# The 32 largest of 576 scores: two rounds on folded halves of 288, two rounds on 576

**Profile.** The page is one execution under the profiler, slowest core; times in us unless marked ns, Lnnn a source line. Parts: engine busy times, 40 slices in busy tenths (PEclk is TensorE's granted clock), DMA queues, the critical chain, the costliest instruction groups (busy, mean ns, idle before and its releaser), DMA issues.

```text
span 1187.3 us, 23778 instructions
## 1 busy us (share of the span) xinstructions
PE 1134.3 (96%) x8552; PEld 995.0 (84%) x8552; DVE 846.0 (71%) x1679; ACT 727.7 (61%) x1741; POOL 662.9 (56%) x1085
## 2 busy tenths in 40 slices
PE   4668999999999999999999999999999999999997
PEld 2456999999999999999999999988888888888886
DVE  7999999999999999999999991545422223223121
ACT  4888888888888888888888884444322222222221
POOL 3899778877779777779777773012222222222221
PEclk9766999999999999999999999999999999999999
DMA  5340012001021010121100102530020020010000
GB/s 172 101 135 19 14 46 81 17 16 34 22 75 47 15 33 8 32 66 51 33 15 15 33 1 72 196 125 1 1 72 1 1 72 1 0 54 1 1 36 18
DMA packets 53028, 51.34 MB, mean 43 GB/s; under 512 B 9136, under 2 KB 40368, under 8 KB 52912
## 3 DMA queue, kind: packets, MB, share of 16 engines
q1 hardware_dynamic: 52912, 49.83, 14.1%
HBM read 40.37 MB, written 9.44 MB: 42 GB/s over the span
## 4 chain that ended last, share of the span: by engine, by line
PE 90%; POOL 5%; DVE 2%; issue 1%; ACT 0%; DMA 0%; SPq 0%; POOLq 0%
PE ps L542 19%; PE ps L560 17%; PE ps L577 17%; PE ps L598 17%; PE ps L521 7%; PE ps L495 7%; PE ps L506 5%; POOL w_in_lo L905 2%; POOL w_out_lo L905 1%; PE ps L507 1%; DVE best L820 1%; DVE work L829 1%; POOL bias_and_sums L945 1%; POOL scores L950 1%; POOL qT_twice_lo L919 0%
## 5 line engine op out<-in xcount | busy, mean ns | idle before, releaser
L820 DVE MAX8 best<-work 128x8 f32<-128x576 f32 x432 | 310.7, 747 | 0.1
L1000 POOL TENSOR_TENSOR elu_lo<-elu_h,elu_hi 128x512 fp32r<-128x512 f32 x72 | 92.8, 1289 | 357.9 <-ACT elu_hi L632 357.9
L829 DVE MATCH_REPLACE8 work<-best,work 128x576 f32<-128x576 f32 x288 | 214.1, 743 | 0.0
L885 DVE TENSOR_SCALAR exp_h<-exp_h 128x512 f32<-128x512 f32 x72 | 30.8, 428 | 239.9 <-ACT exp_h L773 239.9
L542 PE MATMUL ps<-xT_hi,w_in_hi 128*128 128x256 f32 x576 | 176.9, 307 | 1.8 <-POOL xT_lo L911 1.8
L560 PE MATMUL ps<-gT_hi,w_out_hi 128*128 128x256 f32 x576 | 172.8, 300 | 0.4 <-DVE gT_lo L841 0.4
L773 ACT ACTIVATE exp_h<-ps 128x512 f32<-128x512 f32 x72 | 43.1, 598 | 199.0 <-PE ps L577 199.0
L542 PE MATMUL ps<-xT_lo,w_in_hi 128*128 128x256 f32 x576 | 163.5, 284 | 0.0
L542 PE MATMUL ps<-xT_hi,w_in_lo 128*128 128x256 f32 x576 | 163.3, 283 | 0.0
L560 PE MATMUL ps<-gT_hi,w_out_lo 128*128 128x256 f32 x576 | 162.2, 282 | 0.0
L560 PE MATMUL ps<-gT_lo,w_out_hi 128*128 128x256 f32 x576 | 161.9, 281 | 0.0
(11 more groups left out here) (75 smaller groups left out, 2934.4 us busy)
## 6 DMA issues: line engine op xcount, KB each, us to landing
qT_twice_raw<-qT SPq DMA_DIRECT2D x128, 64.0 KB, 2.2
w_in_raw<-w_in SPq DMA_DIRECT2D x8, 1024.0 KB, 5.4
w_out_raw<-w_out SPq DMA_DIRECT2D x8, 1024.0 KB, 5.4
kT_halves_raw<-kT SPq DMA_DIRECT2D x64, 72.0 KB, 2.3
ffn_yT<-yT_of_tiles SPq DMA_DIRECT2D x18, 256.0 KB, 2.7
v_rows<-v SPq DMA_DIRECT2D x16, 256.0 KB, 2.9
yT_raw<-ffn_yT SPq DMA_DIRECT2D x4, 1024.0 KB, 5.4
out<-out_rows SPq DMA_DIRECT2D x16, 256.0 KB, 2.5
```

Source lines behind the costliest of these rows:

```text
L820: nc.vector.max(best[:, u.t % 3, 1 + n * EIGHT:1 + (n + 1) * EIGHT], src).then_inc(done, 1)
L829: nc.vector.match_replace(wk[:, u.t % 2, :], best[:, u.t % 3, 1 + n * EIGHT:1 + (n + 1) * EIGHT], src, LOWEST).then_inc(chain if n < 2 els ...
L1000: nc.gpsimd.tensor_tensor(g2_lo[:, f % 2, :], g2[:, f % 2, :], g2_hi[:, f % 2, :], ALU.subtract).then_inc(g2_split, 1)
```

**Timings so far.**

- median of 3 executions: 1189.02 us (1187.31 to 1189.31)
- the profiled execution: span 1187.3 us
- PE busy: 1134.3 us (96%)
- DVE busy: 846.0 us (71%)
- ACT busy: 727.7 us (61%)
- POOL busy: 662.9 us (56%)
- chain that ended last: PE 90%, POOL 5%, DVE 2%, issue 1%
- DVE `max` of 128x576: 310.7 us (x432, 747 ns) and 108.7 us (x144, 755 ns)
- DVE `match_replace` in `work`, 128x576: 214.1 us (x288, 743 ns)

**Task.**

```python
def _attn_ref(q, k, v):                       # q, k, v: (4, 8, 576, 64), 0.1 * randn
    scale = 1.0 / np.sqrt(D)
    scores = scale * np.matmul(q, k.transpose(0, 1, 3, 2))
    kth = np.partition(scores, -32, axis=-1)[..., -32:-31]
    scores = np.where(scores >= kth, scores, -1000000000.0)
    scores = scores - np.max(scores, axis=-1, keepdims=True)
    attn = np.exp(scores)
    attn = attn / (np.sum(attn, axis=-1, keepdims=True) + 1e-09)
    return np.matmul(attn, v)

x = attn_out.transpose(0, 2, 1, 3).reshape(2304, 512)
h = x @ moe_w_in                              # 512 x 2048
x = (h - np.tanh(h)) @ moe_w_out              # 2048 x 512
h = x @ moe2_w_in
g = np.where(h > 0.0, h, np.exp(np.minimum(h, 0.0)) - 1.0)
out = g @ moe2_w_out
```

**Modification.** The products and the copy to SBUF stay as they are. VectorE now begins a unit with two `scalar_tensor_tensor`, called folds. Both combine the second half of the row, read from its PSUM bank (`ps[:, 1]`) and scaled by 1/8, with the first half, read from the SBUF copy (`sc[:, 0:288]`). One writes the larger of each pair to the first half of `work`, the other the smaller to its second half. Rounds 1 and 2 search and clear the larger halves alone (288 values); rounds 3 and 4 search all 576. The 32nd value found is then not always the smallest of the 32 in `best`, so GpSimd first takes the smaller of the 16th and the 32nd in an instruction more. TensorE may overwrite the scores' banks only when both folds of the unit before are done, and the order of VectorE's operations changes.

```diff
--- before.py
+++ after.py
@@ -203,7 +203,7 @@
         g_at = at[0]
         gt_hi, gt_lo, gt_raw = place_split("gT", [P, 2, N])
         gt_tanh = place("tanh_h", [P, 2, N], offset=g_at)
-        best = place("best", [P, 3, 1 + TOP])
+        best = place("best", [P, 3, 2 + TOP])
         small = place("bias_and_sums", [P, 11])
         bias = [small[:, 0:2], small[:, 2:4]]
         sums = [small[:, 4:5], small[:, 5:6]]
@@ -254,7 +254,7 @@
         blank_set, ident_set, floor_set, zeros_set, power_set = (
             sem("blank_set"), sem("ident_set"), sem("floor_set"), sem("zeros_set"), sem("power_set"))
         w_high, w_split = sem("w_high"), sem("w_split")
-        scored, copied = sem("scored"), sem("copied")
+        scored, copied, folded, bounded = sem("scored"), sem("copied"), sem("folded"), sem("bounded")
         chain, chain_late = sem("chain"), sem("chain_late")
         biased, cut, exped, summed, inverted, normed = (
             sem("biased"), sem("cut"), sem("exped"), sem("summed"), sem("inverted"), sem("normed"))
@@ -487,6 +487,7 @@
                     pe.wait_ge(k_split, k_split_of[u.batch, 2 * u.pair + 1 if u.tail else u.head] + 1)
                     products = ((q_hi, keys_hi), (q_hi, keys_lo), (q_lo, keys_hi))
                 after(pe, copied, u.t)
+                after(pe, folded, 2 * u.t)
                 parts = ((0, 2 * u.pair), (1, 2 * u.pair + 1)) if u.tail else ((place_, u.head),)
                 terms = [(e, h, l, r) for e, h in parts for l, r in products]
                 for i, (e, h, l, r) in enumerate(terms):
@@ -804,29 +805,39 @@
                 hi, lo, raw = w2_out_piece(c)
                 nc.vector.tensor_tensor(lo, raw, hi, ALU.subtract).then_inc(w2o_split, 1)
 
+            def fold(u, op, half):
+
+                if half == 0:
+                    ve.wait_ge(copied, u.t + 1)
+                nc.vector.scalar_tensor_tensor(out=wk[:, u.t % 2, half * HALF:(half + 1) * HALF], in0=ps[:, 1, 0:HALF],
+                                               scalar=SCALE, in1=sc[:, u.t % SCORES, 0:HALF], op0=ALU.mult, op1=op
+                                               ).then_inc(folded, 1)
+
+            def row(u, n):
+                return wk[:, u.t % 2, 0:HALF] if n < 2 else wk[:, u.t % 2, :]
+
             def top(u, n):
 
-                src = sc[:, u.t % SCORES, :] if n == 0 else wk[:, u.t % 2, :]
                 done = chain if n < 2 else chain_late
                 if n == 0:
-                    ve.wait_ge(copied, u.t + 1)
+                    ve.wait_ge(folded, u.t * 2 + 1)
                     after(ve, biased, u.t - 2)
                 elif n == 1:
                     ve.wait_ge(chain, u.t * 4 + 2)
                 elif n == 2:
                     ve.wait_ge(chain, u.t * 4 + 4)
+                    ve.wait_ge(folded, u.t * 2 + 2)
                 else:
                     ve.wait_ge(chain_late, u.t * 3 + 2)
-                nc.vector.max(best[:, u.t % 3, 1 + n * EIGHT:1 + (n + 1) * EIGHT], src).then_inc(done, 1)
+                nc.vector.max(best[:, u.t % 3, 1 + n * EIGHT:1 + (n + 1) * EIGHT], row(u, n)).then_inc(done, 1)
 
             def drop(u, n):
 
-                src = sc[:, u.t % SCORES, :] if n == 0 else wk[:, u.t % 2, :]
                 if n < 2:
                     ve.wait_ge(chain, u.t * 4 + 2 * n + 1)
                 else:
                     ve.wait_ge(chain_late, u.t * 3 + 1)
-                nc.vector.match_replace(wk[:, u.t % 2, :], best[:, u.t % 3, 1 + n * EIGHT:1 + (n + 1) * EIGHT], src,
+                nc.vector.match_replace(row(u, n), best[:, u.t % 3, 1 + n * EIGHT:1 + (n + 1) * EIGHT], row(u, n),
                                         LOWEST).then_inc(chain if n < 2 else chain_late, 1)
 
             def difference(i):
@@ -846,18 +857,20 @@
             for s in range(-1, LAST + 1):
                 new, old = unit(s), unit(s - 1)
                 if new:
-                    top(new, 0)
+                    fold(new, ALU.max, 0)
+                    fold(new, ALU.min, 1)
                 if old:
                     top(old, 2)
                 if new:
-                    drop(new, 0)
+                    top(new, 0)
                 if old:
                     drop(old, 2)
                 if new:
-                    top(new, 1)
+                    drop(new, 0)
                 if old:
                     top(old, 3)
                 if new:
+                    top(new, 1)
                     drop(new, 1)
                 if h_in.get(s - 1, -1) >= EARLY:
                     g_low_part(h_in[s - 1])
@@ -930,9 +943,12 @@
             def biases(u):
 
                 po.wait_ge(chain_late, u.t * 3 + 3)
+                nc.gpsimd.tensor_scalar(best[:, u.t % 3, TOP + 1:TOP + 2], best[:, u.t % 3, TOP:TOP + 1],
+                                        best[:, u.t % 3, TOP // 2:TOP // 2 + 1], LOWEST, ALU.min, ALU.max).then_inc(bounded, 1)
+                po.wait_ge(bounded, u.t + 1)
                 after(po, exped, u.t - 1)
-                nc.gpsimd.tensor_tensor(bias[u.t % 2], best[:, u.t % 3, 0:TOP + 1:TOP],
-                                        best[:, u.t % 3, TOP:0:1 - TOP], ALU.subtract).then_inc(biased, 1)
+                nc.gpsimd.tensor_tensor(bias[u.t % 2], best[:, u.t % 3, 0:TOP + 2:TOP + 1],
+                                        best[:, u.t % 3, TOP + 1:0:-TOP], ALU.subtract).then_inc(biased, 1)
 
             def sum_eps(u):
                 i = u.t % 2
```

**Predicted.** Before about 120 us VectorE and GpSimd were taken to share the limit, after it TensorE. Gains of 2 us (first five units), 2 us (next 18) and 0 (the rest) sum to 4 us: 1185.0 us, range 1175.0 to 1194.0.

**Outcome.** Slower: a run takes 1.1% more time than it did.

The changed kernel takes 1201.14 us (median of 4, 1200.97 to 1202.25) against 1189.09 us (1187.31 to 1189.31), a ratio of 1.0109 with a 95% interval of 1.0095 to 1.0123. It is 12 us slower, though VectorE is busy 44 us less.

What follows compares the result with a forecast made beforehand.

Steps and rivals of the forecast that it cites:

- the price of that instruction: GpSimd, each unit: one more one-column instruction, priced at 0.22 us, or 0.3 us with its wait.
- the 18 units that split weights: The 18 units after the first five: gain between 0 and 0.2 us each, 2 us in all, GpSimd setting the pace.
- The strongest case against: GpSimd's extra 0.3 us in 18 units plus TensorE stalls, 5 + 6 us less 2, about 1198 us; slower had chance 0.2.
- TensorE's wait for the folds: Before new scores, in the case for slower: TensorE stalls 0.05 us in each of 120 units, 6 us.
- VectorE's saving: VectorE's chain per unit: four instructions on 288 values take away 1.2 us, two folds return 0.8; net 0.4 of 4.8 us.
- The first five units: Units ahead of the weight splitting: should gain 5 x 0.4 = 2 us from VectorE's shorter chain.
- The long stretch after 120 us: From about 120 us to the last unit: TensorE full, so a shorter VectorE chain brings 0 to 2 us, summed as 0.

**Why the prediction was wrong.**

**The main cause.** The change puts one more small instruction per unit on GpSimd, and in the slots in which GpSimd splits the weights, and in those in which it splits the next batch's keys, it sets the pace. Put alone into the kernel before, the instruction (the minimum of the 16th and the 32nd value) made it 1202.5 us, 1.24% slower; taken out of the changed kernel it left 1188.4 us, as fast as before. The 12 us are this instruction: 8.5 us over 16 units of weight splitting, 0.53 us each, of which the next unit makes good 0.9 us, and the rest in three later steps of 0.9, 1.7 and 2.1 us, each where GpSimd splits the keys of the next batch.

**The step that failed** is the price of that instruction and the balance drawn with it. The prediction priced it at "0.22 us or 0.3 with its wait" and then let the 18 units that split weights still gain "between 0 and 0.2 us each". From the start of the reciprocal to the start of the normalisation GpSimd takes 1.29 us where it took 0.70 us: 0.59 us for an instruction of 0.26 us busy time. The prediction had read GpSimd as 97% busy there and said that it "now sets the pace"; with that, any addition to it is a loss in full, whatever VectorE saves. Its gain of 2 us for these units contradicts its own reading of the profile. That VectorE was also almost full (29.56 of 30 us) hid this: the two were close to each other, GpSimd the slower. The kernel before, relieved of one other small instruction on GpSimd (the adding of 1e-9 to the row sums), took 1184.7 us, 0.25% faster; with VectorE's chain shortened by the folds and GpSimd's work as before it took 1188.4 us, no faster.

**The strongest case against** was right in kind and too small. It gave GpSimd 5 us (0.3 us in 18 units), and TensorE's wait for the folds 6 us, with 1198 us as the sum. The first is 8.5 us and more. The second is nothing: the kernel before with a wait for VectorE's first search added took 1188.0 us, ratio 1.0005, though TensorE waits 21.0 us in it in the first 120 us. With the wait for the folds in place and the minimum moved to VectorE the kernel took 1188.6 us.

**VectorE's saving** was put at 0.4 us a unit and is 0.28 us, 4.54 us where it was 4.82 us. The parts were sized well: a search of 288 values takes 0.37 us (0.365 predicted), the two folds 0.74 us (0.8 predicted). What was left out is 0.16 us of gaps, where the second removal now comes right behind the second search and the next fold right behind that removal; the order before had another unit's instruction in between. Moving the minimum onto VectorE filled the larger gap and cost nothing, 1188.6 us in all.

**The first five units** were to gain 2 us. Read from ScalarE's cut, the first instruction of a unit that uses GpSimd's biases, they gained 1.3 us up to the fourth unit, and 0.2 us were left by the sixth; without the minimum 0.8 us.

**The long stretch after 120 us** was forecast at no gain because TensorE is full. For the folds that holds, with a remainder: with GpSimd relieved, the folds in place and VectorE at 4.5 us, the units from the 22nd to the last take 594.7 us, against 595.2 us before. But the changed kernel takes 599.1 us there. The prediction took the stretch as one with one limit. In some 20 of its slots GpSimd splits the next batch's keys as well. Where it splits two pieces a slot, from the 106th to the 109th unit, it was the limit before already, at 5.56 us a unit, and is at 6.17 us after: there the instruction costs its 0.6 us in full. Where it splits one piece a slot, the two steps cost 0.9 and 1.7 us, less than 0.59 us a slot. ScalarE's wait for the biases, 7.5 us from 90 to 600 us before, is 26.3 us after.

**What the folds are worth** depends on who else is at the limit. With the minimum on VectorE, the 1e-9 left out and the folds in place the kernel takes 1181.4 us; without folds but with the same relief 1184.7 us. The folds are then worth 3.2 us, and both together are 0.5% faster than the kernel before. As a row's largest weight before the division is exp(0) = 1, adding 1e-9 to the sum changes no float32, so this version computes the same.

**What to carry to other kernels.**

Where two engines are near full, find the one that paces the stretch (the one whose results the others wait for, slot by slot) before counting a saving on the other, and count everything that the change adds to it as lost time in full. Price a small instruction by the distance between the starts of its neighbours with it and without it, not by its duration: here 0.59 us for 0.26 us. Put it on the engine that the change relieves, in a gap where a dependent instruction waits anyway, and then test by relieving the pacing engine whether the saving shows.

**What the runs showed of the hardware.**

A small instruction more on GpSimd costs about twice its duration, 0.59 us for 0.26 us, and only a small part of that is the wait for a result. In place of the minimum and a dependent subtraction, two instructions that need nothing from each other made the kernel 1199.0 us, 2 us better of 12; from the reciprocal's start to the normalisation's it was 1.19 us with them, 1.29 us with the dependence and 0.70 us without the minimum. The same one-column minimum is 0.26 us on GpSimd and 0.20 us on VectorE, but start to start it costs 0.59 us on GpSimd and nothing in VectorE's gap. The Trainium skill's page GPSIMD Engine Reference, section 3.1, says that an instruction reaches GpSimd through two hops of software where VectorE has one; the durations agree in direction, and no run here separates that part.

A fold whose two operands both lie in SBUF collides with GpSimd; one that reads PSUM and SBUF does not. With both in SBUF the kernel took 1213.2 us instead of 1201.1 us, and GpSimd's one-column minimum, 261 to 263 ns in the changed kernel, lasted up to 791 ns when it met the folds. The Trainium skill's page SBUF — State Buffer, section "SBUF: two separate sides", describes a port pair that VectorE (in an instruction with two SBUF inputs) and GpSimd hold in turn for whole instructions; the trace agrees in that the minimum that began at 308.41 us, 0.15 us into a pair of folds, ended with the pair at 309.1 us. It waited for both folds, so a turn for GpSimd between the two is not what this trace shows.
